# Attention's first bodies written out one operation at a time, and another order in the repeated body

**Profiler page.** The page is one execution under the profiler, slowest core; times in us unless marked ns, Lnnn a source line. Parts: engine busy times, 40 slices in busy tenths (PEclk is TensorE's granted clock), DMA queues, the critical chain, the costliest instruction groups (busy, mean ns, idle before and its releaser), DMA issues.

```text
span 847.0 us, 28312 instructions
## 1 busy us (share of the span) xinstructions
PE 786.8 (93%) x12144; PEld 729.8 (86%) x12144; DVE 580.4 (69%) x1092; ACT 448.4 (53%) x856; POOL 334.2 (39%) x388
## 2 busy tenths in 40 slices
PE   1688999999989998799999999999999999999998
PEld 1567878778777887679989989989999999999998
DVE  5578999999979999739527426426657855747544
ACT  6758888888878877455224124124344423323221
POOL 8868788888868783124000000000023222121220
PEclk9999999999999999999999999999999999999999
DMA  9213211111111100310000000001363132221311
GB/s 299 60 55 118 56 58 51 59 46 56 49 52 50 51 16 21 124 58 0 1 1 1 1 0 0 0 1 66 114 165 68 29 105 55 83 47 37 101 32 56
DMA packets 63524, 47.49 MB, mean 56 GB/s; under 512 B 40624, under 2 KB 57520, under 8 KB 63408
## 3 DMA queue, kind: packets, MB, share of 16 engines
q1 hardware_dynamic: 63408, 45.79, 18.7%
HBM read 36.27 MB, written 9.44 MB: 54 GB/s over the span
## 4 chain that ended last, share of the span: by engine, by line
PE 64%; DVE 19%; ACT 7%; issue 6%; DMA 2%; POOL 1%; SPq 0%; DVEq 0%; ACTq 0%; POOLq 0%
PE dense_ps L1114 17%; PE dense_ps L1116 17%; PE dense_ps L1115 17%; DVE w_more L697 6%; DVE t L701 5%; DVE state_pair L742 2%; ACT t L481 2%; DVE ul_pair L726 1%; PE front_ps L854 1%; DVE state L733 1%; PE side_ps L957 1%; ACT ul_pair L481 1%; DVE yf L746 1%; PE extra_ps L916 1%; PE z_ps L895 1%
## 5 line engine op out<-in xcount | busy, mean ns | idle before, releaser
L1332 POOL TENSOR_TENSOR vn_f<-vn_f 128x384 f32<-128x384 f32 x24 | 29.3, 1222 | 372.5 <-DMA vn_f<-x_rows 227.3
L1116 PE MATMUL dense_ps<-w_spatial_pair,vn_pair 128*128 128x384 f32 x336 | 112.3, 334 | 0.0
L1114 PE MATMUL dense_ps<-w_spatial_pair,vn_pair 128*128 128x384 f32 x336 | 112.3, 334 | 0.0
L1115 PE MATMUL dense_ps<-w_spatial_pair,vn_pair 128*128 128x384 f32 x336 | 112.3, 334 | 0.0
L697 DVE TENSOR_TENSOR w_more<-t_ps,ident_band_lower 64x256 f16<-64x256 f32 x192 | 79.8, 416 | 4.1 <-PE t_ps L877 1.6
L701 DVE STREAM_TRANSPOSE t<-z 128x512 f16<-128x512 f16 x96 | 64.8, 693 | 4.5 <-ACT z L481 4.5
L1571 DVE TENSOR_TENSOR vn_pair<-vn_f,vn_pair 128x384 fp32r<-128x384 f32 x48 | 31.1, 649 | 52.1 <-ACT vn_pair L1339 52.1
L1116 PEld LDWEIGHTS dense_ps<-w_spatial_pair,vn_pair 128*128 128x128 f32 x336 | 63.1, 188 | 0.0
L1114 PEld LDWEIGHTS dense_ps<-w_spatial_pair,vn_pair 128*128 128x128 f32 x336 | 63.1, 188 | 0.0
L1115 PEld LDWEIGHTS dense_ps<-w_spatial_pair,vn_pair 128*128 128x128 f32 x336 | 63.1, 188 | 0.0
L1371 ACT ACTIVATE vn_f<-vn_f,quarter 128x384 f32<-128x384 f32 x24 | 14.8, 617 | 88.7 <-DVE vn_f L1565 88.7
(11 more groups left out here) (222 smaller groups left out, 2507.5 us busy)
## 6 DMA issues: line engine op xcount, KB each, us to landing
qT_in<-in_q SPq DMA_DIRECT2D x24, 256.0 KB, 2.7
k_in<-in_k SPq DMA_DIRECT2D x24, 192.0 KB, 2.4
v_in<-in_v SPq DMA_DIRECT2D x24, 192.0 KB, 2.4
x_rows<-vn_f SPq DMA_DIRECT2D x96, 48.0 KB, 2.1
vn_f<-x_rows SPq DMA_DIRECT2D x24, 192.0 KB, 2.4
outT<-g_f SPq DMA_DIRECT2D x6, 576.0 KB, 4.0
w_spatial_f<-in_w_spT SPq DMA_DIRECT2D x3, 768.0 KB, 6.4
w_in_f<-in_k SPq DMA_DIRECT2D x3, 576.0 KB, 7.6
```

The source lines that it names most:

```text
L1114: mm(out, lhs(LO), rhs(HI), start=first, stop=False)
L1115: mm(out, lhs(HI), rhs(LO), start=False, stop=False)
L1116: return mm(out, lhs(HI), rhs(HI), start=False, stop=last)
L1332: tt(ta[:, r], ta[:, r], xt[:, r], ALU.mult).then_inc(zr_full, 1)
```

**Timings so far.**

| | before |
|---|---|
| time, median of 3 runs | 848.26 us (846.49 to 855.68) |
| profiled execution: its own time, its span | 848.75 us, 847.0 us |
| granted TensorE clock, mean of the profiled execution | 0.996 of full speed |
| busy over the span: PE, DVE, ACT, POOL | 786.8, 580.4, 448.4, 334.2 us |

**Reference program.**

```python
k_n = k / (np.linalg.norm(k, axis=-1, keepdims=True) + 1e-06)
for t in range(S):
    kt, vt, bt = (k_n[:, :, t], v[:, :, t], beta[:, :, t, None])
    y[:, :, t] = np.einsum('bhd,bhde->bhe', q[:, :, t], state)
    v_old = np.einsum('bhde,bhd->bhe', state, kt)
    state = state + bt[:, :, :, None] * np.einsum('bhd,bhe->bhde', kt, vt - v_old)
x = y.transpose(0, 2, 1, 3).reshape(B, S, H * D)
h = np.maximum(x @ w_in, 0.0)                      # block 1: u, v = halves of h
gated = u * (w_spatial @ layernorm(v) + b_spatial) # per batch, over the steps
x = gated @ w_out
theta = x @ w_theta                                # block 2
y = x + w_tok_r @ (x * cos(theta)) + w_tok_i @ (x * sin(theta))
out = y + np.maximum(y @ w_ch, 0.0)
```

**Patch.** Three things are done. The loop over `bodies` is replaced on all five engines: bodies -5 to 3 are written out as a plain list of calls, each engine with an order of its own, and a loop over `steady` (bodies 4 to 27) follows. In that loop the order within a body differs from before on DVE (`s_rests` now in front of `u_rests`, `r_rests` in front of the second `mask`, the two halves of a level placed otherwise), on ACT (`s_highs` and `r_highs` in front of `newton`, `a_highs` between the two `n_diags`), on GpSimd (a new order; `a_rests` one body earlier, `query` one body later) and on PE (`level_w(y, 3)` in front of `level_w(x, 0)`); SyncE loads q one body later. And in the written-out part the key-norm groups are loaded later than before, behind the first loads of k and q. No function's body changes; only the calls and their order.

The diff, with the middle of the written-out lists cut:

```diff
-    bodies = range(-5, NU + 3)
+    steady = range(4, NU + 4)
...
 
         norm_load(0)
         sp.dma_start(beta, beta_dram).then_inc(beta_in, 16)
-        for j in bodies:
-            p, x = j + 5, j
+        k_load(0)
+        norm_load(1)
+        q_load(0)
+        k_load(1)
+        q_load(1)
+        sp.wait_ge(consts_half, 1)
+        sp.dma_start(halved[C:P, :], halved[0:C, :]).then_inc(halves_in, 16)
+        sp.dma_start(masks[C:P], masks[0:C]).then_inc(halves_in, 16)
+        norm_load(2)
+        k_load(2)
+        q_load(2)
+        norm_load(3)
+        norm_load(4)
+        v_load(0)
+        v_load(1)
+        k_load(3)
+        q_load(3)
+        norm_load(5)
+        norm_load(6)
+        norm_load(7)
+        q_load(4)
+        k_load(4)
+        v_load(2)
+        k_load(5)
+        q_load(5)
+        sp.wait_ge(summed, len(GROUPS))
+        sp.dma_start(win_raw[:, LO, :].rearrange("p (k n) -> p k n", n=DF),
+                     win_dram.rearrange("(k p) n -> p k n", p=P)).then_inc(win_in, 16)
+        k_load(6)
+        q_load(6)
+        k_load(7)
+        q_load(7)
+        v_load(3)
+        k_load(8)
+        for j in steady:
+            p, i, x = j + 5, j + 4, j
+            if live(i):
+                q_load(i)
             if live(x):
                 v_load(x)
             if live(p):
                 k_load(p)
...
     def gpsimd(pool):
...
         constants()
-        for j in bodies:
-            k, f, x, o = j + 3, j + 1, j, j - 4
-            if live(f):
-                z_even(f)
-            if live(x):
-                a_rests(x)
-            if live(o) and pair_of(o) == 0:
-                x0_rests(o)
+        keys(0)
+        key_rests(0)
+        key_betas(0)
+        beta_rests(0)
+        query(0)
+        more_constants()
+        keys(1)
+        key_betas(1)
+        query(1)
+        z_even(0)
+        z_odd(0)
+        key_rests(1)
+        z_even(1)
+        beta_rests(1)
+        query(2)
+        keys(2)
+        key_betas(2)
+        key_rests(2)
+        n_rests(0)
+        beta_rests(2)
+        z_odd(1)
+        a_rests(0)
+        keys(3)
+        query(3)
+        key_rests(3)
+        key_betas(3)
+        z_even(2)
+        beta_rests(3)
+        z_odd(2)
+        a_rests(1)
+        n_rests(1)
+        keys(4)
...
+        for j in steady:
+            k, g, f, x, o = j + 3, j + 2, j + 1, j, j - 4
+            if live(g):
+                query(g)
             if live(x):
                 n_rests(x)
             if live(f):
+                z_even(f)
                 z_odd(f)
             if live(k):
                 keys(k)
                 key_betas(k)
+            if live(o) and pair_of(o) == 0:
+                x0_rests(o)
+            if live(k):
                 key_rests(k)
-            if k == 0:
-                more_constants()
+            if live(f):
+                a_rests(f)
             if live(k):
                 beta_rests(k)
-                query(k)
             if 0 <= j - WIN_BODY - 1 < 2 * KX:
                 win_rests(j - WIN_BODY - 1)
+
 
 
...
     def scalar(act, values):
...
-        for j in bodies:
+        query(0)
+        key_T(0, 1)
+        norm_squares(1)
+        key_T(0, 0)
+        query(1)
+        norm_roots(1)
+        norm_squares(2)
+        n_highs(0)
+        query(2)
+        n_diags(0, C)
+        n_diags(0, 0)
+        first_t(0)
+        norm_squares(3)
+        key_T(1, 1)
+        level_z(0, 0)
+        key_T(1, 0)
+        norm_squares(4)
+        query(3)
...
+        for j in steady:
             i, g, f, x, y, n, v = j + 4, j + 2, j + 1, j, j - 1, j - 2, j - 3
             if live(v):
                 x_copy(v)
@@ -598,19 +753,19 @@
                 last_z(n)
             if live(y):
                 level_z(y, 2)
+            if live(v) and updates(v):
+                s_highs(v)
             if live(n):
+                r_highs(n)
                 newton(n)
             if live(x):
                 first_t(x)
             if live(n):
-                r_highs(n)
                 z_rests(n)
             if live(f):
                 n_highs(f)
             if live(g):
                 key_T(g, 1)
-            if g == 0:
...
-            if live(v) and updates(v):
-                s_highs(v)
             if live(g):
...
             if live(f):
                 n_diags(f, C)
+                a_highs(f)
                 n_diags(f, 0)
-                a_highs(f)
...
     def vector(dve):
...
-        for j in bodies:
+        mask(0, 1)
+        mask(0, 0)
+        norm_sums(2)
+        norms(1, range(5))
+        level_w(0, 0, 0)
+        level_w(0, 0, C)
+        norm_sums(3)
+        level_t(0, 0)
+        level_w(0, 1, 0)
+        r_full(0)
+        level_w(0, 1, C)
+        mask(1, 1)
+        level_t(0, 1)
+        mask(1, 0)
+        level_w(0, 2, 0)
+        level_w(0, 2, C)
+        norm_sums(4)
+        level_t(0, 2)
...
+        for j in steady:
             f, x, y, n, v = j + 1, j, j - 1, j - 2, j - 3
             if live(y):
                 level_w(y, 2, 0)
                 level_w(y, 2, C)
             if live(f):
                 mask(f, 1)
-            if f == 0:
-                norms(1, range(5))
             if live(n):
...
                 level_t(y, 2)
-            if y == 0:
-                norm_sums(7)
+            if live(n):
+                r_rests(n)
...
-            if 0 <= f < 2:
-                norm_sums((2, 5)[f])
-            if live(n):
-                r_rests(n)
+            if live(y):
+                level_w(y, 3, 0)
             if live(x):
                 level_w(x, 0, 0)
             if live(y):
-                level_w(y, 3, 0)
+                level_w(y, 3, C)
             if live(x):
                 level_w(x, 0, C)
-            if x == 0:
-                norm_sums(3)
-            if live(y):
-                level_w(y, 3, C)
+            if live(v) and updates(v):
+                s_rests(v)
             if live(n):
                 u_rests(n)
             if live(x):
                 level_t(x, 0)
-            if x == 0:
-                norm_sums(4)
             if live(y):
                 level_t(y, 3)
-            if y == 0:
-                norms(2, (0, 1))
             if live(x):
                 level_w(x, 1, 0)
                 level_w(x, 1, C)
-            if live(v) and updates(v):
-                s_rests(v)
+            if live(y):
+                level_w(y, 4, 0)
             if live(n):
                 y_full(n)
             if live(y):
-                level_w(y, 4, 0)
+                level_w(y, 4, C)
             if live(x):
                 level_t(x, 1)
-            if x == 0:
-                norm_sums(6)
-            if live(y):
-                level_w(y, 4, C)
-            if y == 0:
-                norms(2, (2, 3, 4))
             if live(n) and updates(n):
                 s_full(n)
+
 
 
     def tensor(pe, values):
...
-        for j in bodies:
+        flip(0, 1)
+        flip(0, 0)
+        products(0, 1)
+        products(0, 0)
+        first_t(0)
+        flip(1, 1)
+        level_w(0, 0)
+        level_z(0, 0)
+        flip(1, 0)
+        level_w(0, 1)
+        products(1, 1)
+        level_z(0, 1)
+        products(1, 0)
+        level_w(0, 2)
+        flip(2, 1)
+        level_z(0, 2)
+        flip(2, 0)
+        first_t(1)
+        level_w(0, 3)
+        products(2, 1)
...
+        for j in steady:
             g, f, x, y, n = j + 2, j + 1, j, j - 1, j - 2
             if live(n):
...
@@ -1032,10 +1315,10 @@
                 z_rests(n)
             if n == NU - 1:
                 values(1)
+            if live(y):
+                level_w(y, 3)
             if live(x):
                 level_w(x, 0)
-            if live(y):
-                level_w(y, 3)
             if live(g):
                 flip(g, 1)
             if live(n):
```

More of the change, by code:

```diff
@@ L310, in sync @@
                 k_load(p)
[L311 to L329, removed]
     def gpsimd(pool):
@@ L453, in gpsimd @@
         constants()
-        for j in bodies:
-            k, f, x, o = j + 3, j + 1, j, j - 4
-            if live(f):
-                z_even(f)
-            if live(x):
-                a_rests(x)
-            if live(o) and pair_of(o) == 0:
-                x0_rests(o)
+        keys(0)
[30 more added lines that the diff above has]
+        keys(4)
+        key_betas(4)
+        key_rests(4)
+        query(4)
+        beta_rests(4)
+        z_even(3)
+        n_rests(2)
+        z_odd(3)
+        a_rests(2)
+        keys(5)
+        z_even(4)
+        key_betas(5)
+        query(5)
+        key_rests(5)
+        beta_rests(5)
+        keys(6)
+        key_rests(6)
+        a_rests(3)
+        n_rests(3)
+        a_rests(4)
+        z_odd(4)
+        key_betas(6)
+        beta_rests(6)
+        for j in steady:
+            k, g, f, x, o = j + 3, j + 2, j + 1, j, j - 4
+            if live(g):
+                query(g)
             if live(x):
```

(217 more changed lines are left out.)

**After the run.** Faster: a run takes 1.2% less time than it did.

| | before | after |
|---|---|---|
| time, median | 850.01 us (846.49 to 855.68, 4 runs) | 838.05 us (837.33 to 839.32, 4 runs) |
| ratio to before | | 0.9881, 95% interval 0.9847 to 0.9914 |
| profiled execution: its own time, its span | 848.75 us, 847.0 us | 837.72 us, 836.0 us |

The account below looks back on a forecast made before the run. It took GpSimd's in-order stream to hold the opening, and DVE, PE and GpSimd to be near full in the steady body: 848 - 8 - 9.5, about 831 us, 8 times in 10 between 817 and 847.

Parts of the forecast that it names:

- I give back 8 us: Opening of attention: of some 13 us of GpSimd waits outside the steady part, 8 us would be saved.
- GpSimd's waits for the high part of N: Opening: six in-order waits, 18.3 us idle, longest 5.7 us; the written-out lists put key work into them.
- the load of q ahead of the norm keys: Opening: the written-out lists load q before most norm keys; no separate size given.
- the wait of 11.1 us for the first split key: Opening: PE once waits 11.1 us for a split key, held by GpSimd's in-order stream.
- I count 0.5 us of the 0.9: Steady body: two DVE gains, 0.4 and up to 0.53 us, cut to 0.5 by PE; 9.5 us over 19 bodies.
- The rest of the state, moved in front of the subtraction that waited for ScalarE: Steady body on DVE: it fills the subtraction's wait for ACT, 7.1 us in 17 bodies; 0.4 us a body.
- the prediction's 13.5: Steady part: a body takes about 13.5 us before the change, from 230 us for 17 bodies.
- The collision: Steady body: DVE's rest of the state, 1082 ns against 552, collides with GpSimd; new order may save up to 0.53 us.
- this limit, from 27.82 of 30: Steady body: PE, busy 27.82 of 30 us, leaves little more than 7% of a body to gain.
- The dense part keeps its time: The dense part of the kernel: no operation is added and its time stays unchanged.
- The rival, GpSimd waiting for ScalarE and not catching up, with 857 us: Steady body: GpSimd waits for ACT every body, which grows 0.9 us; 857 us; slower by over 1% given 0.08.

**Why the prediction was right in direction, and where its size was off.**

The prediction was 831 us, within 817 to 847; the measured 838.05 lies inside. It counted on 17.5 us, 8 from the opening and 9.5 from the repeated body, and 10 to 12 came.

**The main cause.** Some 6 of the 10 to 12 us come from the written-out opening, by the order of its operations. With the opening alone the kernel took 840.6 us beside 846.9 (ratio 0.9928), with the new order of the repeated body alone 844.0 (0.9960), and the two make up the whole change (0.9881). Inside the opening it is the start of unit 0's inverse that counts: the transposes with which it begins ran on TensorE from 29.2 us on before and at 21.95 us after. Two things in the old lists had held them, as the timelines show, before:

```profile
15.19 1.00 ACT L481 ACTIVATE kq<-front_ps 128x1024 f16<-128x1024 f16 x1
...
25.95 0.73 POOL L399 TENSOR_TENSOR z<-z,ident_band_lower 128x256 f16<-128x256 f16 x1
...
28.30 1.17 PE L854 MATMUL front_ps<-kq,kbT 64*64 64x128 f16 x18 [1.11 <-ACT kbT L481]
...
29.49 0.73 PE L866 MATMUL t_ps<-ident_band_lower,z 64*64 64x64 f16 x13
```

and after:

```profile
11.36 1.02 ACT L553 ACTIVATE kq<-front_ps 128x1024 f16<-128x1024 f16 x1
...
21.07 0.73 POOL L417 TENSOR_TENSOR z<-z,ident_band_lower 128x256 f16<-128x256 f16 x1
21.95 0.64 PE L1073 MATMUL t_ps<-ident_band_lower,z 64*64 64x64 f16 x16 [3.18 <-POOL z L417]
```

ScalarE served q and the key norms of later units first: unit 0's first transposed keys, done on TensorE at 12.1 us, were copied at 15.2 us only (after, without a wait, at 11.4), and the high part of N was taken 1.3 us after N was there (after, at once). So the matrix `z` that the inverse starts from was ready at 26.7 us, after at 21.8. Then TensorE had the first product of unit 1 in front, another 2.5 us. With the preparation of unit 1 alone put back in front of unit 0's inverse, on TensorE and with its copies on ScalarE, the first transposes came at 28 us, the first output 6.4 us later, and the kernel took 843.7 us (ratio 0.9955): most of what the opening gives was gone. So unit 0 first is needed; that it is enough by itself was not tried, and by the trace of before it alone could have brought the transposes forward by 2.5 us of the 7.2 at most.

**"I give back 8 us" in the opening: the size was nearly right, the way to it only in part.** In the trace the fourth output came 8.2 us earlier; timed, the opening alone gave 6.3 us. The prediction saw that in-order streams hold each other up, and GpSimd's waits for the high part of N did fall, from 18.3 to 8.5 us. But it looked for the cause in GpSimd's own order and in the load of q ahead of the norm keys, so that the nearness of its 8 us is partly luck. The loads moved nothing that the times show: put back early in the changed kernel, it took 837.1 us (ratio 0.9889); moved late in the kernel before, 846.5 (1.0005). GpSimd's waits were a symptom: the high part of N was late since ScalarE and TensorE served later units first, and with unit 1 put back in front the waits rose to 13.0 us. And the wait of 11.1 us for the first split key, read as part of the loss, stayed (10.3 us).

**"I count 0.5 us of the 0.9" a body, 9.5 us in all: the term that was too large.** The shift was as described. The rest of the state, moved in front of the subtraction that waited for ScalarE, fell from 1082 to 559 ns an operation, and that wait from 7.1 to 2.9 us in about as many bodies. Yet a body went from 13.3 us, output to output (the prediction's 13.5 came from counting operations in a stretch), only to 12.96 to 13.14 on average, and the body's order alone, timed, gave 2.9 us. The trace shows 5.0 us between the fourth and the 20th output, but 2.4 of these are two bodies of before that took 13.61 and 15.35 us where none of the others took over 13.32; in the longer one the granted clock was 0.57 for 4 us:

```profile
250.00:254.00 4.00, 4.00 (x96) 3.64 (x91) 2.65 (x7) 2.64 (x5) 2.50 (x4) 0.57 0.01 4
```

Two things stand against the count in the body, and one behind it:

- The collision moved. The rest of r now takes 707 ns for 552, so of the 0.53 us only 0.37 stay on DVE. GpSimd's collisions moved too: the second half of the scaled keys fell from 1129 to 829 ns, but the second step of the inverse's start now takes 1126 ns where it took 731, and the rest of N 1264 where it took 1156, 0.2 us a body more in all. Its groups from 100 to 330 us, before and after:

```profile
L375 POOL TENSOR_TENSOR n_rest<-na,n_high 128x512 f16<-128x512 f32 x18 | 20.8, 1156 | 0.0
...
L425 POOL TENSOR_TENSOR kb_pair<-kn,beta_up 128x384 f16<-128x384 f32 x16 | 18.1, 1129 | 0.0
...
L399 POOL TENSOR_TENSOR z<-z,ident_band_lower 128x256 f16<-128x256 f16 x17 | 12.4, 731 | 1.3
```

```profile
L393 POOL TENSOR_TENSOR n_rest<-na,n_high 128x512 f16<-128x512 f32 x18 | 22.8, 1264 | 0.0
...
L417 POOL TENSOR_TENSOR z<-z,ident_band_lower 128x256 f16<-128x256 f16 x17 | 19.1, 1126 | 1.3
...
L443 POOL TENSOR_TENSOR kb_pair<-kn,beta_up 128x384 f16<-128x384 f32 x16 | 13.3, 829 | 0.0
```

- A new wait came in. DVE now waits for TensorE's level product, 6.7 us over 18 bodies where it had waited 0.7 over 17. TensorE is busy 29.07 of 30 us in the fullest stretch. The prediction had named this limit, from 27.82 of 30, but read it as a floor of the body, and it isn't: with a third of two products' matmuls left out of every repeated body the shortest bodies stayed at 12.64 us, only the long ones grew fewer, and the kernel took 833.4 us.
- The end of attention gave 2 us back. "The dense part keeps its time" was right: from the last output to the end it took 474.0 us before and 474.3 after. But from the 20th output to the last it took 49.8 and 51.7 us, and TensorE's granted clock was low for longer there, as the last section shows. The new order is not the only way to it: with the opening alone, whose repeated body has the old order, the same stretch took 51.0 us.

**The rival, GpSimd waiting for ScalarE and not catching up, with 857 us,** did not come. GpSimd now does wait, 16.6 us in 18 bodies, for the high part of A, which it had waited for once, 4.9 us, in the same stretch before; but its wait for the high part of N shrank from 36.5 to 22.0 us, so the two together fell from 41.4 to 38.6, and even where it was busy 28.95 of 30 us (130 to 160 us) a body took 13 us.

**The collision, read from two durations,** fits every trace. The two operations concerned are the ones of the repeated body that combine two inputs from SBUF; those of the same size with one input in PSUM keep 539 to 558 ns in every order. The Trainium skill, GPSIMD Engine Reference, section Key points, says that GpSimd shares its SBUF interfaces with VectorE and that there is contention with DVE instructions that have two SBUF inputs; the 1082 and 707 ns here, beside 552 to 559 undisturbed, agree.

**What to carry to other kernels.**

In a software pipeline that is unrolled by guards, the first bodies inherit an order made for a full pipeline: operations that prepare the next unit stand in front of those that carry the first one. Look in the timeline for the first operations of the longest chain and for what stands before each of them on its own engine, rather than for the engine that waits longest. When an operation is moved away from a collision between two engines, look for the one of the same kind that takes its place, and count only the difference.

**What the runs showed of the hardware that was not expected.**

TensorE's matmuls were slow far into the start, and the granted clock of the profile does not show it. In the changed kernel's timeline the same batch of 24 products takes 1.49 us at 36.93 us and 0.86 us at 47.87:

```profile
36.93 1.49 PE L1061 MATMUL front_ps<-kq,kbT 64*64 64x128 f16 x24
...
47.87 0.86 PE L1061 MATMUL front_ps<-kq,kbT 64*64 64x128 f16 x24
```

The granted clock reads 1.00 from 0 to 54 us all the same. From 56 to 62 us it reads 0.50, the lower of its two levels (1.2 of 2.4 GHz), and there matmuls of one form (`z_ps<-z,w_more`, eight in a row) take the long time of the start again: 0.63 us at 44.86 and at 60.66 us, 0.39 or 0.40 at 45.44 and 53.73. So in these traces the 1.00 of the start does not tell the clock; the duration of one form of matmul does. In the kernel before the long times last to 61 us.

What this costs is not shown. In all eight traces the batch still takes 1.49 us at 39.5 us or later, so that no run has an opening at the short times to compare with.

In the last units of attention TensorE's stream had a gap, and the granted clock then fell to the lower level again for a time. After, 330 to 345 us:

```profile
330.00:335.00 5.00, 3.02 (x118) 2.54 (x116) 3.52 (x8) 1.22 (x3) 0.00 (x0) 1.00 0.92 323
335.00:340.00 5.00, 4.67 (x100) 4.10 (x94) 4.42 (x10) 1.36 (x3) 0.00 (x0) 0.55 0.39 155
340.00:345.00 5.00, 4.21 (x109) 3.33 (x107) 2.63 (x6) 2.73 (x7) 0.00 (x0) 0.77 0.01 3
```

TensorE was busy 3.02 of 5 us, then the clock was 0.55 and 0.77 of full speed. The time that the stretch from the 20th output to the last takes goes with it. Count the clock lost as length times (1 - granted clock): with the old order in the repeated body the stretch took 48.0, 49.8 and 51.0 us for 0, 1.7 and 3.4 us lost (the kernel before with late loads, the kernel before, the opening alone), with the new order and all matmuls 51.0 us for 1.7 us lost, 51.7 and 51.9 for 3.4 and 53.3 for 5.1. No run changed the clock alone, so this is an agreement of seven traces and no more.
